# The old tile's last w_out block ahead of the new tile's first hidden block, at nine tile changes

## The diff under test

In TensorE's program the last `down` of a tile (block 15) is issued at the end of its own tile, and no longer behind the next tile's block 0. In ACT's and VectorE's programs the activation of block 15 is issued before the splitting of the next tile's x, and no longer behind it. The last tile's end stays as it was.

```diff
@@ scalar (ACT)
                     last = makes_next(g)
+                    (softplus if g < TILES else elu)(n, t)
                     if f == FB - 1 and g < 2 * TILES - 1:
 
                         act.wait_ge(h_ready, n + 1)
...
                         for kk in range(KB - 1 if last else KB):
                             split_high(g + 1, kk)
-                    (softplus if g < TILES else elu)(n, t)
                     if f == 0 and g > 0:
                         (y_copy if g <= TILES else out_copy)(g - 1)
@@ vector
                     last = makes_next(g)
+                    (softplus if g < TILES else elu)(n, size(g))
                     if f == FB - 1 and g < 2 * TILES - 1:
                         for kk in range(KB - 1 if last else KB):
                             split_low(g + 1, kk)
-                    (softplus if g < TILES else elu)(n, size(g))
                     if f == 0 and g > 0:
                         (y_copy if g <= TILES else out_copy)(g - 1)
@@ tensor
                     if f < FB:
                         hidden(g, f)
-                    if f == 0:
-                        (down if g <= TILES else down_out)(g - 1, FB - 1)
                     for u, step in working(g * FB + f):
...
                         if step == 4 and f == FB:
                             x_product(u)
+                    if f == FB and g < LAST_TILE:
+
+                        (down if g < TILES else down_out)(g, FB - 1)
```

## What the kernel has to compute

```python
kv = np.einsum('bhsd,bhse->bhde', k_s, v)          # q_s, k_s: softmax over d, over tokens
x  = np.einsum('bhsd,bhde->bhse', q_s, kv)         # -> 2304 x 512
# layer 1
h = x @ w_in                                       # 512 -> 2048
g = np.maximum(h, 0.0) + np.log1p(np.exp(-np.abs(h)))   # softplus
x = g @ w_out                                      # 2048 -> 512
# layer 2
h = x @ w_in2
g = np.where(h > 0.0, h, np.exp(np.minimum(h, 0.0)) - 1.0)   # ELU
out = g @ w_out2
```

## Baseline

| | us |
|---|---|
| median of three runs | 845.53 (845.12 to 845.63) |
| the profiled execution's own time | 844.95 |
| its span in the trace | 843.2 |
| TensorE matmuls busy | 836.1 (99%) |
| TensorE weight loads busy | 714.1 (85%) |
| VectorE busy | 369.7 (44%) |
| ACT busy | 350.7 (42%) |
| GpSimd busy | 307.9 (37%) |

### One profiled run, no edit

The page is one execution under the profiler, slowest core; times in us unless marked ns, Lnnn a source line. Parts: engine busy times, 40 slices in busy tenths (PEclk is TensorE's granted clock), DMA queues, the critical chain, the costliest instruction groups (busy, mean ns, idle before and its releaser), DMA issues.

```text
span 843.2 us, 11683 instructions
## 1 busy us (share of the span) xinstructions
PE 836.1 (99%) x4490; PEld 714.1 (85%) x4490; DVE 369.7 (44%) x739; ACT 350.7 (42%) x704; POOL 307.9 (37%) x272
## 2 busy tenths in 40 slices
PE   8999999999999999999999999999999999999998
PEld 7777777777787789999998888888888888999997
DVE  5586786657766653233243223322242223223222
ACT  4867665445545443344665223222232223223222
POOL 4987733333323222223878222222222222222221
PEclk9999999999999999999999999999999999999999
DMA  9983202222111200003441000100010001001001
GB/s 189 247 240 62 43 1 43 43 43 43 26 32 29 43 1 2 1 1 86 128 133 56 1 0 1 51 0 1 1 51 0 1 1 51 0 1 38 1 1 37
DMA packets 83831, 36.40 MB, mean 43 GB/s; under 512 B 73152, under 2 KB 73408, under 8 KB 83776
## 3 DMA queue, kind: packets, MB, share of 16 engines
q1 hardware_dynamic: 82512, 35.26, 16.6%
q10 hardware_dynamic: 1264, 0.41, 0.2%
HBM read 30.93 MB, written 4.72 MB: 42 GB/s over the span
## 4 chain that ended last, share of the span: by engine, by line
PE 95%; DVE 2%; SPq 1%; DMA 1%; issue 1%; POOL 0%; ACT 0%; ACTq 0%; DVEq 0%
PE h L1088 30%; PE y L1123 16%; PE y L1106 16%; PE h L1093 15%; PE y L1127 8%; PE y L1110 7%; PE u L1038 1%; PE u L1055 1%; PE h L1073 1%; PE u L1073 1%; DMA early<-in_q_dram 1%; PE y L1047 0%; SPq L330 0%; DVE g_hi L880 0%; SPq L341 0%
## 5 line engine op out<-in xcount | busy, mean ns | idle before, releaser
L475 POOL TENSOR_TENSOR g_lo<-fold,g_hi 128x512 fp32r<-128x512 f32 (+1 forms) x159 | 188.0, 1182 | 474.5 <-DVE fold L893 282.9
L1088 PE MATMUL h<-x_hi,w_hi 128*128 128x512 f32 (+1 forms) x464 | 170.5, 367 | 0.3 <-ACT x_hi L588 0.3
L1088 PE MATMUL h<-x_hi,w_lo 128*128 128x512 f32 (+1 forms) x464 | 170.6, 368 | 0.0
L890 DVE SCALAR_TENSOR_TENSOR g_hi<-fold,h 128x512 fp32r<-128x512 f32 (+1 forms) x80 | 50.8, 635 | 267.7 <-PE y L1127 233.6
L615 ACT ACTIVATE fold<-h 128x512 f32<-128x512 f32 (+1 forms) x80 | 44.4, 555 | 260.7 <-PE h L1093 260.7
L880 DVE SCALAR_TENSOR_TENSOR g_hi<-h,fold 128x512 fp32r<-128x512 f32 (+1 forms) x78 | 49.5, 635 | 152.3 <-PE y L1110 121.4
L1093 PE MATMUL h<-x_lo,w_hi 128*128 128x512 f32 (+1 forms) x464 | 113.7, 366 | 0.0
L1088 PEld LDWEIGHTS h<-x_hi,w_hi 128*128 128x128 f32 x464 | 87.1, 188 | 12.7 <-ACT x_hi L588 0.7
L1088 PEld LDWEIGHTS h<-x_hi,w_lo 128*128 128x128 f32 x464 | 87.1, 188 | 11.5
L1093 PEld LDWEIGHTS h<-x_lo,w_hi 128*128 128x128 f32 x464 | 85.0, 188 | 10.6
L1106 PE MATMUL y<-g_hi,w_hi 128*128 128x512 f32 (+1 forms) x240 | 90.3, 376 | 0.0
(11 more groups left out here) (150 smaller groups left out, 1245.7 us busy)
## 6 DMA issues: line engine op xcount, KB each, us to landing
w_raw<-in_moe_w_in_dram SPq DMA_DIRECT2D x24, 256.0 KB, 4.2
w_raw<-in_moe_w_out_dram SPq DMA_DIRECT2D x24, 256.0 KB, 3.9
out_dram<-ubuf SPq DMA_DIRECT2D x17, 256.0 KB, 2.4
ubuf<-in_q_dram SPq DMA_DIRECT2D x40, 72.0 KB, 2.4
ubuf<-in_k_dram SPq DMA_DIRECT2D x20, 128.0 KB, 2.5
ubuf<-in_v_dram SPq DMA_DIRECT2D x20, 128.0 KB, 2.6
early<-in_moe_w_in_dram SPq DMA_DIRECT2D x8, 256.0 KB, 4.0
early<-in_moe_w_out_dram SPq DMA_DIRECT2D x8, 256.0 KB, 4.3
```

Of the source, the lines that this page charges most:

```text
L475: nc.gpsimd.tensor_tensor(g_lo[:, n % 2, 0:t], fold[:, n % 2, 0:t], g_hi[:, n % 2, 0:t].bitcast(F32), ALU.subtract).then_inc(glo_done, 1)
L890: nc.vector.scalar_tensor_tensor(out=g_hi[:, n % 2, 0:t], in0=a, scalar=-1.0, in1=h, op0=ALU.add, op1=ALU.max).then_inc(ghi_done, 1)
L1088: nc.tensor.matmul(hidden_bank(n)[:, 0:t], w(f // 4, kk)[:, f_cols(f)], x_hi[:, kk, 0:t], start=(kk == 0 and w is w_in_hi), stop=False)
```

## Measured

New time over old: 1.0155, so slower.

| | before | after |
|---|---|---|
| median, us | 845.33 (845.02 to 845.63) | 858.33 (857.03 to 859.23) |
| span of the profiled execution, us | 843.2 | 856.7 |

The change makes the kernel 13.0 us slower: the ratio is 1.0155, 95% interval 1.0139 to 1.0171. The prediction had the direction and most of the places, but not the size: 854.0 us, with a range to 857.0.

A forecast was written before the change was run, and what follows sets the result against it. The prediction took TensorE to bound the kernel, busy for nearly the whole span. Bank waits of 6.2 us plus 2.6 us for g_lo minus 0.7 us for x_hi made 8.1 us slower: 854.0 us, range 850.5 to 857.0.

The forecast's parts named there:

- the reason that the prediction gave: At tile changes the old tile's last w_out block fills TensorE's time between the new tile's first two hidden blocks; slower 0.93.
- The third hidden block waits for the PSUM bank of the first: At tile changes, until VectorE's last reading: about 1.05 us at four softplus entries, 0.4 us at five ELU entries; 6.2 us.
- The saved wait for the high part of x (x_hi) at the first change: At one change only, a short wait for x_hi goes, 0.7 us of weight load, covered by the split's longer lead.
- The wait for g_lo, the low part of the moved block's g: At the change into the second layer, behind GpSimd's two weight pieces: 2.4 us, 2.6 us with the weight load.
- the new order of ACT leaves the end of g_lo on GpSimd where it is: At the change into the second layer, g_lo still ends at 445.79 on GpSimd despite ACT's new order.
- The restarts may cost somewhat more: On TensorE's path, restarts might add somewhat to the 8.1 us sum; no size given.
- The sum of the prediction, 8.1 us: Over all tile changes, 6.2 + 2.6 - 0.7 = 8.1 us slower, all on TensorE's path.

## Afterwards

### Why the prediction was right in direction and too small in size

The main cause of the 13.0 us is that TensorE's last w_out block of a tile stood between the new tile's first two hidden blocks and covered other engines' latencies; moved ahead, it uncovers them. With that block moved alone, and the activation left behind the split of x, the kernel took 854.97 us, 9.7 us above the kernel before. Putting the activation ahead too added 3.4 us (858.33): in the traces 3.7 us more at the change into the second layer, and 0.45 us less at the change from tile 3 to 4. The halves don't add. The activation ahead alone cost 11.0 us (855.92), but in waits for the new tile's x and some slow matmuls behind the longest of them, and with the block moved as well these waits are gone.

So the direction was right for the reason that the prediction gave. The size was too small, because three costs were missing or too low.

- **The third hidden block waits for the PSUM bank of the first: right.** Forecast: 1.05 us at a change into a softplus tile, 0.4 us into an ELU tile. Measured: 1.03 and 1.09 us at the changes from tile 2 to 3 and 3 to 4, and 0.39 to 0.46 us at the four within the second layer. With four banks in place of two from tile 3 on, these losses went to zero. The kernel then took 853.17 us, 5.2 us less; some 4 us of that are the bank, the rest is a shorter stretch of low clock at the change into the second layer.
- **The saved wait for the high part of x (x_hi) at the first change: about right.** That change cost 1.22 us and the like one after it 1.83, so about 0.6 us came back; forecast was 0.7.
- **A term was missing at the first two changes: 1.6 us.** There a small product of the attention follows the third block, and its operand is late as well: at the first change ACT's exponent ends at 131.49 and TensorE, idle for 0.77 us, starts the product at 131.55. At the second change it is idle for 0.79 us; in the kernel before it didn't stand idle at either. The sum looked at the hidden blocks and at g_lo alone. With the block moved alone the same wait stood there (1.6 us); with the activation moved alone it did not.
- **The wait for g_lo, the low part of the moved block's g, was priced too low: 3.43 us and not 2.6.** The prediction said that the new order of ACT leaves the end of g_lo on GpSimd where it is. ACT did, but the new order of VectorE did not: the split of x moved beside GpSimd's weight pieces, and GpSimd's three operations took 4.5 us instead of 3.5. With the block moved alone, and the split ahead of them, they took 3.5 us again, and the low part of the block started 2.4 us late, as forecast. With g_lo made ahead of the weight pieces the kernel took 852.39 us, 5.9 us less than with the whole change.
- **The step that failed by most: the wait was priced as idle time, and what followed it at next to nothing.** "The restarts may cost somewhat more" was 2.8 us: after 3.3 us of idleness the granted clock was 0.50, and 16 matmuls took 6.27 us instead of 3.45. With the same wait filled with unused matmuls the clock stayed at 1.00 and the kernel took 855.63 us, 2.7 us less.

The sum of the prediction, 8.1 us, plus 1.6 for the small products, 0.8 for GpSimd beside VectorE and 2.8 for the clock, is 13.3; the traces show 13.4 us over the nine changes.

### What to carry to other kernels

A piece of work that TensorE does between two dependent blocks may be the cover of another engine's latency: before moving it, follow each buffer that the next blocks reuse, and ask how much TensorE work is left between a block and the reuse of its bank. When an order changes on two engines, check the third that shares time with them, operation by operation in the same microseconds. Price a wait of TensorE of some microseconds by what the matmuls behind it cost too: here 2.8 us behind a wait of 3.3 us. If such a wait can't be removed, give TensorE something to do in it, and measure whether that pays: here it gave back 2.7 us.

### What the runs showed of the hardware

VectorE and GpSimd slow each other when both subtract tensors in SBUF. At the change from tile 5 to 6 no DMA runs (share 0.00 from 539 to 543 us), and the two lie side by side after the change:

```profile
539.20 3.59 DVE L856 TENSOR_TENSOR x_lo<-xy,x_hi 128x512 fp32r<-128x512 f32 x4
539.43 1.61 POOL L475 TENSOR_TENSOR g_lo<-fold,g_hi 128x512 fp32r<-128x512 f32 x1 [4.15 <-DVE fold L893]
```

and one after the other in the kernel before:

```profile
522.11 1.29 POOL L475 TENSOR_TENSOR g_lo<-fold,g_hi 128x512 fp32r<-128x512 f32 x1 [4.15 <-DVE fold L893]
523.87 2.50 DVE L856 TENSOR_TENSOR x_lo<-xy,x_hi 128x512 fp32r<-128x512 f32 x4 [1.90 <-ACT x_hi L588]
```

Side by side they take 1.1 and 0.3 us more: VectorE's four operations last 3.59 us, and the two engines' work one after the other would be 2.50 + 1.29 = 3.79 us. The Trainium skill, in "SBUF — State Buffer", section "Who interferes with whom", says that these two engines alone contend within the engine side of SBUF, by an exclusive lock on a shared pair of ports. The trace agrees, as the pair side by side is hardly faster than one after the other; no run here took that cause apart further.

TensorE's granted clock fell to half after a pause of 3.3 us at the change into the second layer, in the whole change and again with four PSUM banks. It also fell after a pause of 2.07 us in the run with the activation alone moved ahead. There TensorE first worked for 1.5 us at full clock behind the pause, and with four banks for some 1.3 us. It did not fall after pauses of 1.85 and 1.86 us in the run with the activation alone, nor with the block alone moved, after pauses of 0.3 and 1.7 us with eight matmuls between them. The price differed too: 2.8 us behind 3.3 us of pause in one trace, some 1.6 us behind as long a pause in another. The Trainium skill, in "TensorE: Matmul & The Clock Gate", section "What's actually happening", says that the half clock is the default and that activity releases it; the run whose wait was filled with unused matmuls, at 1.00 throughout, agrees. In the slow stretch 128x512 matmuls started 0.43 us apart, in the fast one 0.23 us.
